# Seven block products instead of eight for the output of a gated network, with its weights split beforehand and streamed

### Which function is being tuned?

```python
def reference(x, filt_r, filt_i, w_in, w_out, w_gate, w_val, w_out2):
    # x 4 x 3008 x 256; hidden widths 2048 and 1536; all float32
    X = np.fft.rfft(x, axis=1)
    y = np.fft.irfft(X * (filt_r + 1j * filt_i)[None], n=3008, axis=1).reshape(12032, 256)
    z = np.maximum(y @ w_in, 0.0) ** 2 @ w_out           # first network
    g = z @ w_gate
    silu = g * (1.0 / (1.0 + np.exp(-g)))
    return silu * (z @ w_val) @ w_out2                   # second network
```

### What does the change do?

- The output weights, too, are used in Strassen's scheme: two hidden blocks (`p`) and two tiles give seven products `M1` to `M7` where eight were made. GpSimd makes the four sums of gated values that they need (`sum_g`); gated blocks wait in SBUF (`g_keep`, `g_brief`), and M6, M7 and M4 of a pair are made during the next pair. Parts of the output are put together by ScalarE, VectorE and GpSimd (`copy_down`, `add_c11`, `add_m35`, ...).
- Tiles 22 and 23 become a 12th pair of 384 columns each half, tiles are paired from 0, and the plain pass goes.
- The weights' sums and splits are made during the first network's pairs, 18 items (`prepare`, `high_prepared`, `low_prepared`), stored to DRAM (`u_d`), and loaded again: a block of gate and value for each of the 144 steps into three buffers (`load_up`), the output weights once (`load_down`).
- `ACT.Silu` replaces the sigmoid and VectorE's multiplication by the gate. Sums and low parts of the tokens (`sum_z`, `low_z`) go from VectorE to GpSimd. Of the low parts of gated values and sums, GpSimd takes those of M4 (`by_pool`).

```diff
-            def quad_down(s, half, c):
-                k, f = divmod(s, NF2)
-                pe.wait_ge(w_lo_done, right_first(s, half))
...
-                product(psum[:, 4 + 2 * half + c, :], (w_out2(0, f, c), w_out2(1, f, c)),
-                        (g_hi[i][:, :], g_lo[i][:, :]), f == 0, f == NF2 - 1).then_inc(quad_used[half], 1)
+            def down(n):
+                k, p, m = ITEMS[n]
+                w = WIDTH2[k]
+                wait_low(pe, n)
...
+                operand = UP_OF[{M1: A11, M2: A12, M3: S4, M4: A22, M5: S1, M6: S2, M7: S3}[m]]
+                bank = {M1: X, M6: X, M2: Y, M7: Y, M3: Z, M4: Z, M5: W}[m]
+                product(psum[:, bank, 0:w], (down_w[:, p, 0, operand, :], down_w[:, p, 1, operand, :]),
+                        (g_hi[n % 4][:, 0:w], g_lo[n % 4][:, 0:w]), p == 0 and m != M6, p == FP2 - 1)\
+                    .then_inc(down_done, 1)
...
-            for n in range(STEPS2):
-                up2(n)
...
             for s in range(QUADS):
                 p5(s)
                 p1(s)
...
-                if s >= 2:
-                    quad_down(s - 2, 0, 0)
...
+                slot(s, 0)
                 p2(s)
                 p6(s)
...
+                slot(s, 1)
+                slot(s, 2)
                 p3(s)
                 p7(s)
...
+                slot(s, 3)
             p4(QUADS - 1)
...
+            for n in range(TAIL, len(ITEMS)):
+                down(n)
```

What stands in which place (`DOWNS` is 42, `FP2` is 6, `LEAD` is 3; a split is made three items ahead of its product):

```diff
+        def down_item(n):
+            k, i = divmod(n, DOWNS)
+            if i < 4 * FP2:
+                p = i // 4
+                return k, p, ((M1, M3, M2, M5) if k == 0 or p in (0, FP2 - 1) else (M3, M1, M2, M5))[i % 4]
+            i -= 4 * FP2
+            if k == PAIRS2 - 1:
+                return k, i % FP2, (M6, M7, M4)[i // FP2]
+            return k, i // 3, (M6, M7, M4)[i % 3]
+        def by_pool(n):
+            k, p, m = ITEMS[n]
+            if k == PAIRS2 - 1:
+                return m == M4 and p % 2 == 1
+            return m == M4
+        def slots_of(s):
+            return [] if s < 3 else [0, 1] if s < NF2 else [0, 1, 2, 3] if s % 2 == 0 else [0, 1, 2]
```

On GpSimd, ScalarE and the queue:

```diff
+            def sum_g(k, p, t):
+                i, w = FP2 * k + p, WIDTH2[k]
+                b11, b21, b22 = [slot[:, 0:w] for slot in g_keep[i % KEEP]]
+                b12 = g_brief[i % BRIEF][:, 0:w]
...
+                dst, in0, in1, op = {T3: (b22, b22, b12, ALU.subtract), T1: (b12, b12, b11, ALU.subtract),
+                                     T2: (b11, b11, b22, ALU.add), T4: (b21, b21, b11, ALU.subtract)}[t]
+                nc.gpsimd.tensor_tensor(dst, in0, in1, op).then_inc(g_sum_done, 1)
+            def low_d(n):
...
+                nc.gpsimd.tensor_tensor(g_lo[n % 4][:, 0:w], g_slot(k, p, m)[:, 0:w], as_f32(g_hi[n % 4][:, 0:w]),
+                                        ALU.subtract).then_inc(d_lo_pool, 1)
-                nc.scalar.activation(gate_act[half][s % 2][:, :], psum[:, RIGHT if half else LEFT, :], ACT.Sigmoid)\
-                    .then_inc(sigm_done, 1)
+                nc.scalar.activation(gate_act[half][s % 2][:, 0:w], psum[:, RIGHT if half else LEFT, 0:w], ACT.Silu)\
+                    .then_inc(swish_done, 1)
+            def load_up(s):
+                if s < 3:
+                    sp.wait_ge(seven_done, 7 * SEVENS1)
+                else:
+                    sp.wait_ge(seven_done, seven_count(4, s - 3))
+                sp.dma_start(as_f32(up_w[s % 3][:, :, :, :]), u_d[s % NF2]).then_inc(up_loaded[s % 3], 16)
```

More of the change, by code:

```diff
@@ L677, in _, with g_home, part_count, joined @@
+        def g_home(s, half):
+            k, f = divmod(s, NF2)
+            return g_slot(k, f // 2, ((M1, M5), (M2, M3))[f % 2][half])
+        def part_count(k, m):
+            return 4 * k + 1 + (M1, M3, M5, M6).index(m)
+        def joined(k, what):
+            order = ("c11", "u3", "c21") if what in ("c11", "u3", "c21") else ("m35", "c12", "c22")
+            return 3 * k + 1 + order.index(what)
+        def last_down(k, m):
+            return ITEM_AT[k, FP2 - 1, m] + 1
         @block.sync
@@ L1023, in _ @@
                     add_y(u)
+            for i in range(ITEMS2):
+                prepare(i)
+                store_prepared(i)
+            for i in range(4):
+                sum_z(0, i)
+            for p in range(7):
+                low_z(0, p)
+            for s in range(QUADS):
+                k, f = divmod(s, NF2)
+                if k and f == 3:
+                    add_m35(k - 1)
+                late = f - (2 if k == 0 else 0)
+                if k + 1 < PAIRS2 and late in (1, 2):
+                    sum_z(k + 1, 2 * late - 2)
+                    sum_z(k + 1, 2 * late - 1)
+                if k and f == 6:
+                    add_c12(k - 1)
+                for j in range(4):
+                    for n in ahead(s, j):
+                        follow(n)
+                if k + 1 < PAIRS2:
+                    for p in {3: (0, 1), 4: (2, 3), 5: (4, 5), 6: (6,)}.get(late, ()):
+                        low_z(k + 1, p)
+                if k and f == 6:
+                    add_c22(k - 1)
+            for n in range(TAIL, len(ITEMS)):
+                follow(n + LEAD)
+                if n == last_down(PAIRS2 - 1, M5) + 1:
+                    add_m35(PAIRS2 - 1)
+                if n == last_down(PAIRS2 - 1, M6) + 1:
+                    add_c12(PAIRS2 - 1)
+                if n == last_down(PAIRS2 - 1, M7) + 1:
+                    add_c22(PAIRS2 - 1)
         @block.scalar
@@ new lines, in copy_down @@
+            def copy_down(k, m):
+                w = WIDTH2[k]
+                act.wait_ge(down_done, last_down(k, m))
+                dst, bank, n = {M1: (o11, X, 0), M3: (o12, Z, 1), M5: (o22, W, 3), M6: (o21, X, 2)}[m]
+                wait(act, out_stored[n], 16 * k)
+                if m == M1 and k:
+                    act.wait_ge(joined_dve, joined(k - 1, "c21"))
+                    act.wait_ge(joined_pool, joined(k - 1, "c22"))
+                elif k == 0:
+                    act.wait_ge(z_stored, 16 * (FIRST + 1))
+                    act.wait_ge(g_used, DONE1)
+                copy(dst[:, 0:w], psum[:, bank, 0:w]).then_inc(part_copied, 1)
@@ L1390, in _ @@
-            quad_high(QUADS - 1, 1)
-            quad_high(QUADS - 1, 0)
-            copy_quad(DOUBLES - 1, 1, 0)
-            copy_quad(DOUBLES - 1, 0, 0)
+                if k and f == 1:
+                    copy_down(k - 1, M3)
+                if k and f == 6:
+                    copy_down(k - 1, M6)
+                for n in ahead(s, 0):
+                    high_d(n)
+                quad_swish(s, 0)
+                if s == 1:
+                    copy_z(FIRST)
+                for j in (1, 2):
+                    for n in ahead(s, j):
+                        high_d(n)
@@ new lines, in _ @@
+                if k and f == 0:
+                    copy_down(k - 1, M1)
+                if k and f == 2:
+                    copy_down(k - 1, M5)
+                if k + 1 < PAIRS2:
+                    for p in {2: (0, 1), 3: (2, 3), 4: (4, 5), 5: (6,)}.get(f - (2 if k == 0 else 0), ()):
+                        high_z(k + 1, p)
+                quad_swish(s, 1)
+                for n in ahead(s, 3):
+                    high_d(n)
+            for n in range(TAIL, len(ITEMS)):
+                high_d(n + LEAD)
+                for m in (M1, M3, M5, M6):
+                    if n == last_down(PAIRS2 - 1, m):
+                        copy_down(PAIRS2 - 1, m)
@@ L1682, in quad_gated @@
+                if half and f % 2 == 0:
+                    if i >= BRIEF:
+                        n = ITEMS[ITEM_AT[divmod(i - BRIEF, FP2) + (M5,)]]
+                        wait_low(dve, ITEM_AT[n])
+                elif i >= KEEP:
+                    dve.wait_ge(g_sum_done, 4 * (i - KEEP + 1))
+                    wait_low(dve, ITEM_AT[divmod(i - KEEP, FP2) + ((M6, M4)[f % 2] if not half else M7,)])
                 if half:
                     dve.wait_ge(right_val_done, SEVENS1 + s + 1)
-                    val = d_full[:, :]
+                    val = d_full[:, 0:w]
@@ L1838, in _ @@
+                for n in ahead(s, 0):
+                    low_d(n)
+                if k and f == 1:
+                    add_c11(k - 1)
+                seed_right(s)
+                if s == 1:
+                    copy_z(FIRST)
+                if k and f == 6:
+                    add_u3(k - 1)
+                for j in (1, 2):
+                    for n in ahead(s, j):
+                        low_d(n)
+                if k and f == 6:
+                    add_c21(k - 1)
                 right_val(s)
-                quad_swish(s, 1)
@@ L2142, in seven @@
+            def seven(s, bank, weights, tokens, start):
                 k, f = divmod(s, NF2)
-                product(psum[:, bank, :], w_quad(weights, f), (zq_hi[k % 2][tokens][:, :], zq_lo[k % 2][tokens][:, :]),
-                        start, True).then_inc(seven_done, 1)
```

(4 more changed lines are left out.)

860 lines of the change are left out of this document (376 added, 484 removed).

### What did one profiled run look like?

How to read it: one execution, slowest core, us unless ns; L and a number is a source line. 1 busy time by engine, 2 the same in 40 slices (tenths; PEclk the granted TensorE clock), 3 DMA queues, 4 the chain that set the end, 5 groups by cost and what they waited for, 6 DMA issues and landing times.

```text
span 2275.8 us, 30831 instructions
## 1 busy us (share of the span) xinstructions
PE 2257.1 (99%) x10497; PEld 1865.6 (82%) x10497; DVE 1636.0 (72%) x2593; ACT 1303.7 (57%) x2357; POOL 130.8 (6%) x173
## 2 busy tenths in 40 slices
PE   9999999999999999999999999999999999999999
PEld 6788888888888888888888888888888888888887
DVE  6667776656677777777668777777777777777776
ACT  5666676654566666666665455555555555555554
POOL 3112222211000000000000000000000000000000
PEclk9999999999999999999999999999999999999999
DMA  9756676754001100110022001101001011011000
GB/s 291 223 163 187 188 210 207 228 165 141 29 1 38 38 19 20 38 38 1 19 102 93 34 1 38 38 1 38 29 10 38 1 38 38 1 38 38 1 19 19
DMA packets 103308, 162.34 MB, mean 71 GB/s; under 512 B 11644, under 2 KB 49756, under 8 KB 103152
## 3 DMA queue, kind: packets, MB, share of 16 engines
q1 hardware_dynamic: 94720, 146.07, 20.0%
q0 software_dynamic: 8432, 14.31, 2.3%
HBM read 106.33 MB, written 54.00 MB: 70 GB/s over the span
## 4 chain that ended last, share of the span: by engine, by line
PE 88%; ACT 4%; DVE 4%; issue 3%; POOL 0%; DMA 0%; ACTq 0%; DVEq 0%; SPq 0%
PE psum L1855 28%; PE psum L1857 28%; PE psum L1856 28%; PE psum L1985 2%; DVE g_full L1557 2%; ACT g_hi L1029 1%; ACT prod L1153 1%; PE psum L1877 1%; ACT yq_hi L1029 1%; DVE psum L1544 1%; ACT e_full L1029 0%; POOL y L1001 0%; ACT turned L1029 0%; DVE m L1440 0%; PE psum L1864 0%
## 5 line engine op out<-in xcount | busy, mean ns | idle before, releaser
L1029 ACT ACTIVATE g_hi<-g_full 128x512 fp32r<-128x512 f32 x488 | 307.6, 630 | 257.1 <-DVE g_full L1557 149.8
L1399 DVE TENSOR_TENSOR g_lo<-g_full,g_hi 128x512 fp32r<-128x512 f32 x488 | 334.7, 686 | 97.4 <-ACT g_hi L1029 91.5
L1855 PE MATMUL psum<-g_hi,m_hi 128*128 128x512 f32 (+1 forms) x768 | 302.0, 393 | 2.0 <-DVE z_raw L1587 0.8
L1857 PE MATMUL psum<-g_hi,m_lo 128*128 128x512 f32 (+1 forms) x768 | 296.2, 386 | 0.0
L1856 PE MATMUL psum<-g_lo,m_hi 128*128 128x512 f32 (+1 forms) x768 | 295.7, 385 | 0.0
L1574 DVE SCALAR_TENSOR_TENSOR prod<-psum,act_out 128x512 f32<-128x512 f32 (+1 forms) x160 | 106.1, 663 | 178.4 <-ACT act_out L1169 178.2
L1855 PE MATMUL psum<-g_hi,m_out 128*128 128x512 f32 (+1 forms) x576 | 221.9, 385 | 0.4 <-DVE g_lo L1399 0.4
L1856 PE MATMUL psum<-g_lo,m_out 128*128 128x512 f32 (+1 forms) x576 | 221.7, 385 | 0.0
L1857 PE MATMUL psum<-g_hi,m_out 128*128 128x512 f32 (+1 forms) x576 | 221.6, 385 | 0.0
L1243 ACT ACTIVATE prod<-psum 128x512 f32<-128x512 f32 x132 | 78.8, 597 | 228.7 <-PE psum L1857 228.7
L1855 PE MATMUL psum<-zq_hi,s_hi 128*128 128x512 f32 x528 | 205.8, 390 | 0.3 <-DVE prod L1608 0.2
(11 more groups left out here) (162 smaller groups left out, 4942.2 us busy)
## 6 DMA issues: line engine op xcount, KB each, us to landing
filt_in<-filt SPq DMA_DIRECT2D x36, 512.0 KB, 4.9
zq_raw<-z_scratch SPq DMA_DIRECT2D x44, 256.0 KB, 3.5
x_in<-x SPq DMA_DIRECT2D x48, 192.0 KB, 5.0
A_scratch<-a_out SPq DMA_DIRECT2D x48, 192.0 KB, 2.3
a_in<-A_scratch SPq DMA_DIRECT2D x36, 256.0 KB, 3.5
B_scratch<-b_out SPq DMA_DIRECT2D x36, 256.0 KB, 2.1
b_in<-B_scratch SPq DMA_DIRECT2D x96, 96.0 KB, 3.7
yq_raw<-v_scratch SPq DMA_DIRECT2D x28, 256.0 KB, 3.5
```

The lines of the kernel that those rows point to most:

```text
L1029: return nc.scalar.activation(dst, src, ACT.Copy)
L1399: return nc.vector.tensor_tensor(dst, full, as_f32(hi), ALU.subtract)
L1855: nc.tensor.matmul(dst, wh, vh, start=start, stop=False, skip_group_check=True)
L1857: return nc.tensor.matmul(dst, wl, vh, start=False, stop=stop, skip_group_check=True)
```

### What were the times without the change?

| | before |
|---|---|
| median of 3 runs | 2282.09 us (2278.91 to 2284.72) |
| profiled execution's own time | 2277.87 us |
| its span | 2275.8 us |
| TensorE busy (PE) | 2257.1 us, 99%, 10497 matmuls |
| VectorE busy (DVE) | 1636.0 us, 72%, 2593 instructions |
| ScalarE busy (ACT) | 1303.7 us, 57%, 2357 instructions |
| GpSimd busy (POOL) | 130.8 us, 6%, 173 instructions |
| moved by DMA | 162.34 MB |
| granted TensorE clock | full in all 40 slices |

### What did the forecast say?

The prediction took TensorE to set the pace where the change acts: 2282 - 54 (matmuls) + 6 (stalls) + 8 (start of the second network) = 2242 us, with 2228 to 2282 us in 8 of 10 cases.

### Faster or slower?

The kernel now needs 2.5% more time.

| | before | after |
|---|---|---|
| median | 2281.85 us (2278.91 to 2284.72, 4 runs) | 2339.25 us (2337.78 to 2341.61, 4 runs) |
| ratio | | 1.0253, 95% interval 1.0235 to 1.027 |
| span of the profiled execution | 2275.8 us | 2338.2 us |
| matmuls | 10497 | 10245 |
| busy: TensorE, VectorE, ScalarE, GpSimd | 2257, 1636, 1304, 131 us | 2246, 1719, 1429, 988 us |

The change made the kernel 57 us slower. It took the matmuls away as counted, and VectorE is busy longer although it has fewer instructions (2359 instead of 2593).

A forecast was written before the change was run, and what follows sets the result against it.

The forecast's parts named there:

- 54 us of matmuls: Second network, TensorE: eight output products become seven and plain tiles a pair, 238.5 fewer 512-column matmuls at 0.2264 us.
- 6 us of stalls: Second network: M4's and M5's products wait for GpSimd's closely filled, fixed-order work; 6 us added.
- 8 us at the start of the second network: First steps have few output products to hide seed latencies, and 8 MB of split weights must arrive; 8 us added.
- the preparation of the weights: First network: about 1 us on two engines per two steps, said to stay hidden.
- VectorE "falls": Second network: VectorE's load falls because the product of gate and sigmoid, 0.68 us twice per step, goes.
- 71 us of 86: Second network: GpSimd's about 44 operations per pair at median 1.61 us, against the 86 us a pair would take.
- The prediction's other side: Second network: GpSimd additions mostly 2.21 us, 97 us a pair, TensorE waits 11 us in 11 pairs; 2357 us; slower 0.09.
- Streaming the weights: Second network: a 0.9 MB block per 7.1 us step, 129 GB/s, its landing hidden by three buffers.

### Why was the prediction wrong?

The forecast was 2242 us, 2228 to 2282; measured were 2339 us, slower by 2.5%. The sum was 2282 us before, less 54 us of matmuls, plus 6 us of stalls by GpSimd's and VectorE's work, plus 8 us at the start of the second network; the preparation of the weights stood in it at nothing.

**The main cause.** In the second network GpSimd's 44 operations a pair and VectorE's operations with both operands in SBUF exclude each other. VectorE's low parts went from 681 to 1082 ns, the seeds and sums that TensorE needs stand behind them in VectorE's order, and a pair took 92.2 us instead of 89.6, with 18 matmuls fewer. Four changed kernels bear it out:

- With 33 of GpSimd's 44 operations cut to 8 columns, waits and order kept, the kernel took 2261 us and TensorE made 1318 matmuls in 300 us instead of 1230.
- With two idle additions put back on GpSimd behind each of them, into a tile that nobody reads, VectorE's low parts went from 736 to 1022 ns and the kernel took 2370 us.
- With one operand of a product moved from SBUF to PSUM, and everything computed, that product went from 1191 to 687 ns and the kernel took 2320 us.
- With eight output products again and everything else of the change kept it took 2292 us. So the seven products, which save 18 matmuls a pair, cost 48 us net.

One part is open. GpSimd's sums also come late for ScalarE, which waited 50 us for them in 700 us. That wait went with the narrow operations and came back with the idle ones, so its share in the loss is not separated from that of VectorE's longer operations. And the exclusion is not the only limit: with all 44 operations on VectorE and none on GpSimd the low parts were back at 685 ns, but VectorE was 89% busy and the kernel took 2348 us.

**The step that failed** is the 6 us of stalls. The prediction priced each engine by itself: VectorE "falls", since the product of gate and sigmoid goes, and GpSimd has 71 us of 86. The second network was counted at 1072 - 54 + 6 + 8 = 1032 us and took 1113, so that about 80 us more were paid there. With GpSimd's operations cut to 8 columns it took 1034 us, so the rest of that sum was near in total, if not term by term (see the start and the end below). The price of GpSimd's addition was taken from a row with 1267, 1609 and 2210 ns (shortest, median, longest), and the spread was taken for a spread of GpSimd alone. It was the sign of the exclusion, in the kernel before already: of the row's 36 additions, the 15 that started beside no operation of VectorE on SBUF took 1.27 to 1.29 us, and the 21 that started during one took 1.59 us or more. What GpSimd waits for VectorE, VectorE waits for GpSimd too. Counted so, a pair of the changed kernel wants 44 x 1.27 = 56 us for GpSimd and 48 x 0.54 = 26 us for VectorE's 48 operations on SBUF alone (0.54 us is what one still takes after GpSimd ends), together 82 of the 86 us. That is an estimate from the trace; that it is too full for a fixed order is argued from it and was not tested.

The prediction's other side, GpSimd at 2.21 us most of the time and 2357 us, came near the time but by another way: the groups of GpSimd's 128x512 operations took 1.29 to 1.74 us on average and it was idle 29% of the time; it was VectorE that was late.

**Preparation "stays hidden"** was wrong as well. Without it the kernel took 2320 us, 19 us less, 13 of them in the first network's pairs. That ScalarE's 0.94 us and VectorE's 1.08 us per item would fit was assumed; both engines do have time on average there (62% and 72% busy before, 700 to 1100 us). But where ScalarE's part stood behind two roundings of tokens and in front of the step's last relu, the item cost 1.2 us a step, and 0.2 to 0.3 in the other steps. With ScalarE's part moved behind that relu and VectorE's behind the next step's last square, the same work in the same steps, the kernel took 2327 us.

**The start and the end.** The start was counted at 8 us of stalls. In the first 60 us of the second network TensorE was idle 5.6 us, against 0.6 before, and from 1244 to 1264 us it made 63 matmuls at a granted clock of 0.91. The end had no term: in the last 60 us TensorE was idle 16.0 us, against 3.8 before. With GpSimd's narrow operations the two were 3.0 and 9.3 us, so part of each belongs to the main cause; no run separates the rest.

**What was right.** The matmuls went as counted, 252 instructions; the part of it that the plain tiles give, 9 us, was measured as 8 in the kernel with eight products. TensorE bounds that kernel as it bounded the one before, with 1325 matmuls in 300 us. Streaming the weights cost nothing: with 8 of 128 columns loaded the kernel took 2339.6 us. Silu instead of sigmoid and product did no harm: ScalarE's operation takes 0.59 to 0.60 us, as the sigmoid did, and with eight products VectorE's load falls from 229 to 180 us in 300, with the tokens' sums and low parts on GpSimd too.

**Was there a way to have the seven products?** Not among those tried. With the right gate left in PSUM, 2320 us; with M4's low parts on VectorE too, the same; with all 44 operations on VectorE, 2348 us; with the right gate in PSUM and the weights prepared in other steps, 2317 us. Another order of VectorE's program in the second network was not tried, nor the gate in PSUM together with the later place of the preparation.

**What beat the kernel before.** Eight output products, the 12th pair, Silu, streamed weights, tokens' sums on VectorE, and preparation with four blocks for the output weights and in the later place: 2276 us against 2281, ratio 0.998 (0.9971 to 0.9989).

### What carries over to other kernels?

VectorE's operations on two SBUF tiles and GpSimd's do not run side by side: add up what both want (here 1.27 us and 0.54 us each, for float32 and 512 columns; other forms were not tried) before work is moved from one to the other, and look first whether one operand can lie in PSUM, which took a product from 1191 to 687 ns. A spread of durations of one and the same shape (1267 to 2210 ns) in an engine's row is a question to the trace, and no range to average. Idle time of an engine hides a new operation only where it lies in a gap of the path: read the step in which it will stand, in its order, and not the mean load.

### What did the runs show of the hardware that was not expected?

- The exclusion holds for a whole instruction in both directions: a product of VectorE that takes 0.69 us alone took 2.19 us beside a 2.12 us subtraction on GpSimd and ended 0.55 us behind it, and in the changed kernel 201 of GpSimd's operations ended 1.12 to 1.17 us behind the one of VectorE during which they had started. VectorE's 128x512 operations on two tensors of which one or both lay in PSUM took 0.67 to 0.70 us in every run, whatever GpSimd did. (The Trainium skill, page "Perfetto Trace Analysis", section "Optimizing Scalar/DVE Operations", warns that work moved between the two might not help. Here, moving six operations a pair from GpSimd to VectorE changed nothing, 2319.6 and 2319.3 us.)
- The granted clock fell where TensorE waited often: it was 0.91 from 2300 to 2320 us and 0.83 from there to the end, where TensorE was busy 16.5 us of 20 and 7.5 of 18.2. Over the whole span its mean was 0.997, against 1.000 in the kernel before.
- ScalarE's operations did not change beside a busy GpSimd: its rounding took 627 ns in the changed kernel and 629 ns before.
